# Two minimum checks on VectorE in place of one, and a new order of the opening's queues

## The chip, the cores and the metric

The kernel runs on one core of a Trainium2 chip. The metric is the device time of one execution in microseconds (us), from the first instruction to the last.

## What is computed

A gated scan with complex decay over 768 steps (4 batches, 8 heads of 48 channels), then a token-mixing and a channel MLP, then a layer norm with another MLP:

```python
mag = np.sqrt(a_re * a_re + a_im * a_im)
scale = np.minimum(mag, 0.999) / (mag + 1e-06)
ar, ai = a_re * scale, a_im * scale
for t in range(S):
    new_re = ar * S_re - ai * S_im
    new_im = ar * S_im + ai * S_re
    S_re, S_im = new_re + kv, new_im          # kv = k[t] outer v[t]
    y[:, :, t] = np.einsum('bhd,bhde->bhe', q[:, :, t], S_re)
...
h = np.maximum(x.transpose(0, 2, 1) @ w_tok1, 0.0) @ w_tok2
u = x + h.transpose(0, 2, 1)
x = u + np.maximum(u @ w_ch1, 0.0) @ w_ch2
...
out = x + np.maximum(layer_norm(x, g_ln) @ w2_ch1, 0.0) @ w2_ch2
```

## The kernel before

The scan is done by tiles of 128 steps: six tiles (n = 0 to 5) for each of four batches, 24 in all. For a tile, the logarithm of the decay and its angle are summed over the steps, and q and k are multiplied by the sums' exponentials and sines. These products are the tile's `hats` (L1250, VectorE: `hat(n, 0)` with the cosine, `hat(n, 1)` with the sine). Six DMAs per tile, three for each hat, lay them out anew as `rows` (`lay_rows(n, r)`, L554, issued by SP), and TensorE works from the rows.

The preparation goes by units `u`: units 0, 1 and 2 are pairs of tiles (768 columns), the later ones single tiles (384 columns). ScalarE does `log_re` (L723), `square` (L711), `inverse_re`, `log_abs2`, `inverse_mag`, `square_eps`, `log_eps`, `grow_q`, `shrink_k`, `angle`, `abs_of_turns`, `cosine` (L797), `sine`, and loads a table of functions at each `use_logs` and `use_turns`. VectorE does `abs2` (L1145), `ratio0`, `inverse_check`, `ratio_step`, `log_step`, `log_scan` (L1181), `half_turn` (L1190), `offset_turns`, `sum_turns` (a scan, L1204), `round_turns` (L1215), `wrap`, `carry_turns`, `grown_qk` (L1237) and the hats.

TensorE's order for tiles 0 to 5: `turn_k` (L1669, first use of the tile's rows), `scores` (L1681), fillers `keep_busy` (L1661), `turn_k` and fillers again, `mix_down` of the tile before (L395 to L397), `outputs` (L1699, L1703), `chunk_state` (L1716). Before tile 0 stand 34 fillers that wait for the first hat. VectorE's `mask` (L1262) stands between `scores` and `outputs`; `keep_khat`, `keep_x` and `round_x` of ScalarE and `rest_x`, `add_state` of VectorE take the results on. After tile 5 comes `mix_tokens(0)`, and from then on MLP work of one batch is laced with the tiles of the next.

All this holds only while no `a_re` is too small. So four checks, one for each batch of `a_re` (`looked[i]`, 128 x 2304), are counted into a flag. In tile 0 TensorE waits for `count_flags` (VectorE), adds the counts up over the partitions (L1847) and only then goes on to `outputs(0, 0)`; after `keep_flag` ScalarE and VectorE branch on the flag to `rest`, or to a slow path. Three of the checks are `look(i)` on ScalarE (a Relu with a sum kept beside it, L844), one is `least(0)` on VectorE (a reduction to the minimum, L1279). `looked[0]` and `looked[1]` lie where the hats of tile 2 go, `looked[2]` and `looked[3]` in `x_u`, where the rows of tile 2 go.

Every engine's queue is an order written out by hand, and so is SP's of the loads: `load_a`, `load_qk`, `load_v` (the inputs of unit or tile), `load_look` (the checks), `load_piece` (a piece of the weights), `lay_rows`. `round_piece(n)` on ScalarE and `rest_piece(n)` on VectorE (L392) split a piece of the weights into a rounded part and its remainder.

## Time and profile before

| | us |
|---|---|
| median of 3 runs | 858.55 (858.37 to 859.13) |
| profiled execution, time | 857.82 |
| profiled execution, span | 856.0 |
| TensorE busy | 816.2 (95%) |
| TensorE's weight loads busy | 767.9 (90%) |
| VectorE busy | 468.1 (55%) |
| ScalarE busy | 413.7 (48%) |

The shares are means over the whole execution. Within the first 100 us VectorE and ScalarE are busy for nearly all of the time, and TensorE does no real work for the first 41 us; later it is the other way round. The granted clock of TensorE is 1.00 of full speed throughout.

### The profile page before, as it was taken

The numbers are of one execution on the slowest core, as the hardware profiler recorded it, in microseconds if no ns is written. First come the engines' busy times: TensorE is split into PE (matmuls) and PEld (weight loads), VectorE is DVE, ScalarE is ACT, GpSimd is POOL, SyncE is SP. The second block draws the span as 40 slices with busy tenths as digits, with TensorE's granted clock in tenths as the row PEclk, the third lists the DMA queues.
The fourth block names the chain that finished last, engine by engine and source line by source line (L and its number), as shares of the span: only waits on it lengthen the run. The fifth ranks groups of instructions, "written<-read, shape, count | busy, mean of one in ns | idle before, by whom it ended". The sixth has DMA issues, their size and how long they took to land.

```text
span 856.0 us, 15990 instructions
## 1 busy us (share of the span) xinstructions
PE 816.2 (95%) x6686; PEld 767.9 (90%) x6686; DVE 468.1 (55%) x781; ACT 413.7 (48%) x728; POOL 26.5 (3%) x39
## 2 busy tenths in 40 slices
PE   0599899999999999999999999999999999999998
PEld 0498899999999999999999999999999899999997
DVE  7998988877667778667724541431322222232212
ACT  8989887777577766576742421321121211112110
POOL 1011001000010000000000000000000000000000
PEclk9999999999999999999999999999999999999999
DMA  9999665555444545243527100000102011010101
GB/s 360 232 157 228 166 144 95 110 140 112 65 73 115 112 84 139 57 84 67 108 24 249 56 1 1 1 1 0 38 1 93 1 37 57 1 37 1 38 1 39
DMA packets 46700, 71.14 MB, mean 83 GB/s; under 512 B 5024, under 2 KB 38048, under 8 KB 46112
## 3 DMA queue, kind: packets, MB, share of 16 engines
q1 hardware_dynamic: 46624, 70.09, 34.5%
q8 instruction: 53, 0.87, 0.5%
q14 instruction: 23, 0.19, 0.1%
HBM read 42.86 MB, written 8.26 MB: 60 GB/s over the span
## 4 chain that ended last, share of the span: by engine, by line
PE 55%; DMA 1%; DVE 1%; SPq 0%; issue 0%; ACT 0%
PE bank L395 17%; PE bank L397 17%; PE bank L396 17%; PE bank L1777 1%; PE bank L1681 1%; DMA rows<-hats 1%; PE bank L1699 0%; PE bank L1703 0%; PE bank L1669 0%; SPq L554 0%; PE bank L1716 0%; DVE turned_x L1401 0%; PE bank L1830 0%; DVE hats L1250 0%; DVE qk_t L1237 0%; DVE x_u L1342 0%
## 5 line engine op out<-in xcount | busy, mean ns | idle before, releaser
L861 ACT ACTIVATE hidden<-bank 128x384 fp32r<-128x384 f32 (+1 forms) x144 | 75.5, 524 | 270.6 <-PE bank L397 270.6
L1326 DVE SCALAR_TENSOR_TENSOR hidden<-bank,hidden 128x384 fp32r<-128x384 f32 (+1 forms) x144 | 85.9, 596 | 203.6 <-ACT hidden L861 203.6
L397 PE MATMUL bank<-ch,hidden 128*128 128x384 f32 x480 | 161.3, 336 | 0.0
L395 PE MATMUL bank<-ch,hidden 128*128 128x384 f32 x480 | 161.1, 336 | 0.0
L396 PE MATMUL bank<-ch,hidden 128*128 128x384 f32 x480 | 160.7, 335 | 0.0
L395 PE MATMUL bank<-turned_x,ch 128*128 128x384 f32 x288 | 102.1, 355 | 0.3 <-DVE hidden L1326 0.3
L397 PE MATMUL bank<-turned_x,ch 128*128 128x384 f32 x288 | 96.9, 336 | 0.0
L396 PE MATMUL bank<-turned_x,ch 128*128 128x384 f32 x288 | 96.8, 336 | 0.0
L395 PEld LDWEIGHTS bank<-ch,hidden 128*128 128x128 f32 x480 | 90.1, 188 | 3.1 <-DVE hidden L1326 0.5
L396 PEld LDWEIGHTS bank<-ch,hidden 128*128 128x128 f32 x480 | 90.1, 188 | 2.1
L397 PEld LDWEIGHTS bank<-ch,hidden 128*128 128x128 f32 x480 | 90.1, 188 | 0.0
L395 PEld LDWEIGHTS bank<-turned_x,ch 128*128 128x128 f32 x288 | 54.2, 188 | 1.8 <-DVE hidden L1326 0.7
L396 PEld LDWEIGHTS bank<-turned_x,ch 128*128 128x128 f32 x288 | 54.2, 188 | 0.0
L397 PEld LDWEIGHTS bank<-turned_x,ch 128*128 128x128 f32 x288 | 54.1, 188 | 0.0
L861 ACT ACTIVATE turned_x<-bank 128x512 fp32r<-128x512 f32 x24 | 14.3, 597 | 81.0 <-PE bank L397 80.9
L1262 DVE TENSOR_TENSOR scratch<-bank,causal 128x512 f32<-128x512 f32 x48 | 32.4, 684 | 36.4 <-PE bank L1681 36.1
L1661 PE MATMUL bank<-ident_r 128*128 128x512 f32 x68 | 20.9, 441 | 31.8 <-DVE hats L1250 31.8
L1326 DVE SCALAR_TENSOR_TENSOR turned_x<-bank,turned_x 128x512 fp32r<-128x512 f32 x24 | 16.6, 691 | 59.4 <-ACT turned_x L861 59.4
L1681 PE MATMUL bank<-rows 96*128 96x128 f32 x352 | 47.2, 278 | 0.0
L1699 PE MATMUL bank<-v_t,scratch 128*64 128x48 f32 x768 | 43.7, 224 | 0.0
L1661 PEld LDWEIGHTS bank<-ident_r 128*128 128x128 f32 x68 | 13.2, 210 | 33.9 <-issue 31.8
L395 PE MATMUL bank<-tok,ch1b 128*128 128x512 f32 x108 | 43.5, 403 | 0.0
(180 smaller groups left out, 1646.2 us busy)
## 6 DMA issues: line engine op xcount, KB each, us to landing
rows<-hats SPq DMA_DIRECT2D x120, 128.5 KB, 4.6
a_t<-in_a_rows_dram SPq DMA_DIRECT2D x18, 384.0 KB, 5.3
qk_t<-in_qk_rows_dram SPq DMA_DIRECT2D x18, 384.0 KB, 5.5
v_t<-in_v_cols_dram SPq DMA_DIRECT2D x24, 192.0 KB, 5.3
plain_ch<-in_moe_w_ch_dram SPq DMA_DIRECT2D x6, 768.0 KB, 7.6
out_dram<-x_u SPq DMA_DIRECT2D x24, 192.0 KB, 2.0
x_kept_dram<-x_u SPq DMA_DIRECT2D x18, 192.0 KB, 3.2
x_u<-x_kept_dram SPq DMA_DIRECT2D x18, 192.0 KB, 3.3
```

Source lines behind the costliest of these rows:

```text
L395: nc.tensor.matmul(ps, lhs_h, rhs_h, start=first, stop=False, skip_group_check=True)
L396: nc.tensor.matmul(ps, lhs_h, rhs_l, start=False, stop=False, skip_group_check=True)
L397: return nc.tensor.matmul(ps, lhs_l, rhs_h, start=False, stop=final, skip_group_check=True)
L861: nc.scalar.activation(hid_parts(m)[0], hid_bank(m), ACT.Relu).then_inc(hidden_rounded, 1)
L1262: nc.vector.tensor_tensor(masked[:, part * 512:(part + 1) * 512].rearrange("p (h t) -> p h t", h=HB), scored(n, part)[:, :].rearrange("p ( ...
L1326: nc.vector.scalar_tensor_tensor(out=lo, in0=hid_bank(m), scalar=0.0, in1=hi.bitcast(F32), op0=ALU.max, op1=ALU.subtract).then_inc(hidden_ ...
L1661: nc.tensor.matmul(filler_ps[:, :], ident_r[:, :], ident_r[:, :].unsqueeze(1).to_broadcast([P, 4, P]), start=True, stop=True)
L1681: last = nc.tensor.matmul(scored(n, part)[:, g * P:(g + 1) * P], rows_of(n)[:, part * HB + g, P:2 * P], rows_of(n)[:, part * HB + g, 0:P], ...
L1699: last = nc.tensor.matmul(y_ps[lo:lo + P // 2, cols], masked[:, h * P + lo:h * P + lo + P // 2], v_head(n, h), start=True, stop=n % NT == 0)
L1777: last = nc.tensor.transpose(turn2_ps[n % 2][:, st * P:(st + 1) * P], xn[q % 2][:, st, ct * P:(ct + 1) * P], ident[:, :])
```

## The change

The check of `a_re`: batches 0 and 1 stay with `look` on ScalarE, batches 2 and 3 go to `least` on VectorE. `least` is no longer a reduction but a TENSOR_SCALAR that writes its input back in place (the minimum with 3e38) and keeps the running minimum in an accumulator. `lay_rows(2, r)` waits for both minima as well, and `sum_turns(0)` for the constants.

The orders of SP, ScalarE and VectorE from the start to tile 8 are written anew. The opening of SP and of VectorE, and the places of `rest` that the prediction speaks of (those of ScalarE's opening too):

```diff
-    SUMMED = 3
+    SUMMED = 2
+    MAG_HUGE = 3.0e38
@@ lay_rows
                 sp.wait_ge(hats_done, 2 * n + r + 1)
+                if n == 2:
+                    sp.wait_ge(minima_done, LOOKS - SUMMED)
@@ SP, before
-            load_a(0) load_a(1) load_v(0) load_v(1) load_v(2) load_look(0) load_piece(1) load_qk(0)
-            load_v(3) load_look(1) load_a(2) load_piece(0) load_qk(1) load_look(2) load_look(3) load_a(3)
-            lay_rows(0, 0) lay_rows(0, 1) lay_rows(1, 0) lay_rows(1, 1) lay_rows(2, 0) lay_rows(2, 1)
-            load_qk(2) lay_rows(3, 0) load_v(4) lay_rows(3, 1) load_a(4) lay_rows(4, 0) lay_rows(4, 1)
-            lay_rows(5, 0) lay_rows(5, 1) load_qk(3) load_piece(2) load_piece(3) load_v(5) load_piece(4) load_a(5)
-            lay_rows(6, 0) lay_rows(6, 1) wait_rows(sp, NT - 1) load_piece(5) ...
@@ SP, after
+            load_a(0) load_a(1) load_piece(0) load_v(0) load_qk(0) load_look(0) load_look(1) load_v(1)
+            load_a(2) load_look(2) load_v(2) load_look(3) load_qk(1)
+            lay_rows(0, 0) lay_rows(0, 1) lay_rows(1, 0) lay_rows(1, 1) load_v(3) load_qk(2)
+            lay_rows(2, 0) load_a(3) lay_rows(2, 1) lay_rows(3, 0) lay_rows(3, 1) load_v(4) load_a(4) load_v(5) load_qk(3)
+            lay_rows(4, 0) lay_rows(4, 1) load_a(5) lay_rows(5, 0) lay_rows(5, 1)
+            load_piece(1) load_piece(2) load_piece(3) load_piece(4) wait_rows(sp, NT - 1) load_piece(5)
+            lay_rows(6, 0) lay_rows(6, 1) ...
@@ ScalarE's opening, before
-            log_re(0) square(0) inverse_re(0) log_re(1) square(1) inverse_re(1)
-            log_abs2(0) inverse_mag(0) square_eps(0) log_eps(0) use_turns() angle(0) angle(1) use_logs()
-            grow_q(0) log_abs2(1) inverse_mag(1) shrink_k(0) square_eps(1) log_eps(1)
-            log_re(2) inverse_re(2) square(2) grow_q(1) shrink_k(1) use_turns() abs_of_turns(0) cosine(0)
-            decay(0) sine(0) look(0) decay(1) abs_of_turns(1) round_piece(act, 0) look(1) cosine(1) look(2)
-            angle(2) keep_khat(0, 0) decay(2) sine(1) use_logs() log_abs2(2) keep_khat(0, 1)
@@ ScalarE's opening, after
+            log_re(0) square(0) inverse_re(0) square(1) log_re(1) inverse_re(1) use_turns() angle(0) use_logs()
+            log_abs2(0) inverse_mag(0) square_eps(0) log_eps(0) log_abs2(1) round_piece(act, 0)
+            inverse_mag(1) square_eps(1) log_eps(1) grow_q(0) shrink_k(0) use_turns() abs_of_turns(0) cosine(0)
+            angle(1) decay(0) sine(0) use_logs() grow_q(1) log_re(2) inverse_re(2) decay(1) look(0) square(2) look(1)
+            keep_khat(0, 0) shrink_k(1) use_turns() abs_of_turns(1) keep_khat(0, 1) cosine(1) angle(2) decay(2) sine(1)
@@ least
-                nc.vector.tensor_reduce(least_re[:, i:i + 1], looked[SUMMED + i], AX.X, ALU.min).then_inc(minima_done, 1)
+                nc.vector.tensor_scalar(looked[SUMMED + i], looked[SUMMED + i], MAG_HUGE, MAG_HUGE, ALU.min, ALU.min,
+                                        accum_out=least_re[:, i:i + 1]).then_inc(minima_done, 1)
@@ VectorE's opening behind ratio_step(1), before
-            log_step(0) log_scan(0) half_turn(0) sum_turns(0) round_turns(0) wrap(0) half_turn(1) carry_turns(0)
-            offset_turns(1) sum_turns(1) log_step(1) log_scan(1) grown_qk(0) abs2(2) ratio0(2) round_turns(1) wrap(1)
-            hat(0, 0) inverse_check(2) hat(0, 1) hat(1, 0) least(0) ratio_step(2) hat(1, 1) grown_qk(1)
-            rest_piece(dve, 0) hat(2, 0) carry_turns(1) mask(0, 0) count_flags() mask(0, 1) half_turn(2) hat(2, 1)
-            keep_flag() hat(3, 0) hat(3, 1) offset_turns(2)
@@ VectorE's opening behind ratio_step(1), after
+            half_turn(0) sum_turns(0) round_turns(0) wrap(0) log_step(0) log_scan(0) rest_piece(dve, 0)
+            log_step(1) carry_turns(0) log_scan(1) grown_qk(0) hat(0, 0) half_turn(1) offset_turns(1) least(0)
+            hat(0, 1) sum_turns(1) round_turns(1) hat(1, 0) hat(1, 1) least(1) wrap(1)
+            ratio0(2) inverse_check(2) ratio_step(2) mask(0, 0) mask(0, 1) grown_qk(1) carry_turns(1)
+            count_flags() hat(2, 0) keep_flag() abs2(2) half_turn(2) hat(2, 1)
@@ VectorE's rest(), tiles 1 to 5, before
-                add_state(0) rest_x(0) mask(1, 0) mask(1, 1) sum_turns(2) abs2(3) log_step(2) log_scan(2)
-                add_state(1) rest_x(1) round_turns(2) wrap(2) mask(2, 0) mask(2, 1) grown_qk(2) hat(4, 0)
-                carry_turns(2) ratio0(3) inverse_check(3) hat(4, 1) ratio_step(3) add_state(2) rest_x(2)
-                mask(3, 0) mask(3, 1) half_turn(3) hat(5, 0) sum_turns(3) hat(5, 1) ...
@@ VectorE's rest(), tiles 1 to 5, after
+                mask(1, 0) rest_x(0) add_state(0) hat(3, 0) mask(1, 1) offset_turns(2) hat(3, 1)
+                sum_turns(2) round_turns(2) log_step(2) log_scan(2) rest_x(1) mask(2, 0) add_state(1) wrap(2)
+                mask(2, 1) grown_qk(2) hat(4, 0) carry_turns(2) ratio0(3) inverse_check(3) ratio_step(3) hat(4, 1)
+                rest_x(2) add_state(2) mask(3, 0) abs2(3) half_turn(3) mask(3, 1) hat(5, 0) hat(5, 1) ...
```

(Calls that stand on a line each in the code are put side by side here.) In the rest of `rest`, `round_piece(act, 1)` goes behind `keep_khat(5, 0)`; `round_piece(act, 5)` and `round_piece(act, 3)` go ahead of `round_u(0, 0)`, and `rest_piece(dve, 5)` behind `mask(6, 0)`; `sum_turns(4)`, `wrap(4)` and `grown_qk(4)` go in among `add_mixed` and `rest_u` of batch 0. TensorE's program is not changed.

## Rows read from the trace of the kernel before

**Rows 1.** What TensorE waited for, 0 to 150 us: total, times, longest.
```profile
PE bank L1661 <- DVE hats L1250: 31.8, 1, 31.8
PE bank L395 <- DVE turned_x L1284: 1.8, 1, 1.8
```

**Rows 2.** Timeline of TensorE: start, duration (us), instruction, idle time before it.
```profile
31.85 9.86 PE L1661 MATMUL bank<-ident_r 128*128 128x512 f32 x34 [31.85 <-DVE hats L1250]
...
45.30 0.19 PE L1847 MATMUL bank<-ones_col,bad 128*1 128x1 f32 x2
...
47.30 0.55 PE L1669 MATMUL bank<-ident,rows 96*128 96x96 f32 x4
...
54.99 0.55 PE L1669 MATMUL bank<-ident,x_u 96*128 96x96 f32 x4
...
62.84 0.55 PE L1669 MATMUL bank<-ident,rows 96*128 96x96 f32 x4
...
71.48 0.55 PE L1669 MATMUL bank<-ident,rows 96*128 96x96 f32 x4 [0.89 <-DMA rows<-plain_hidden]
```

**Rows 3.** VectorE grouped by line, 4 to 50 us: busy us, mean ns, idle before.
```profile
L1204 DVE TENSOR_TENSOR_SCAN plain_ch<-plain_ch 128x768 f32<-128x768 f32 x2 | 3.5, 1758 | 0.1
...
L1145 DVE TENSOR_TENSOR plain_ch<-plain_ch 128x768 f32<-128x768 f32 x3 | 2.9, 955 | 2.9 <-ACT plain_ch L711 2.9
...
L1279 DVE TENSOR_REDUCE least_re<-x_u 128x1 f32<-128x2304 f32 x1 | 2.5, 2546 | 0.0
L1262 DVE TENSOR_TENSOR scratch<-bank,causal 128x512 f32<-128x512 f32 x3 | 2.1, 686 | 0.2 <-PE bank L1681 0.2
...
L392 DVE TENSOR_TENSOR tok<-plain_tok,tok 128x1536 fp32r<-128x1536 f32 x1 | 1.8, 1753 | 0.0
...
L1190 DVE TENSOR_SCALAR plain_ch<-plain_ch 128x768 f32<-128x768 f32 x3 | 1.6, 545 | 0.0
```

**Rows 4.** Timeline of VectorE, 27 to 68 us.
```profile
27.54 0.95 DVE L1145 TENSOR_TENSOR plain_ch<-plain_ch 128x768 f32<-128x768 f32 x1
28.41 0.95 DVE L1151 TENSOR_TENSOR plain_ch<-plain_ch 128x768 f32<-128x768 f32 x1
...
30.74 0.96 DVE L1250 TENSOR_TENSOR hats<-plain_ch 128x768 f32<-128x768 f32 x1
...
32.49 0.95 DVE L1250 TENSOR_TENSOR hats<-plain_ch 128x768 f32<-128x768 f32 x1
...
43.60 0.14 DVE L1425 TENSOR_SCALAR step_low<-least_re 128x1 f32<-128x1 f32 x1
...
61.74 0.96 DVE L1250 TENSOR_TENSOR plain_hidden<-plain_ch 128x768 f32<-128x768 f32 x1
...
63.70 0.96 DVE L1250 TENSOR_TENSOR plain_hidden<-plain_ch 128x768 f32<-128x768 f32 x1
...
67.17 0.35 DVE L1190 TENSOR_SCALAR scratch<-scratch 128x384 f32<-128x384 f32 x1
```

**Rows 5.** ScalarE grouped by line, 4 to 50 us.
```profile
L711 ACT ACTIVATE plain_ch<-plain_ch 128x1536 f32<-128x1536 f32 x3 | 4.4, 1472 | 0.2 <-DMA plain_ch<-in_a_pairs_dram 0.2
L844 ACT ACTIVATE plain_turned<-plain_turned,floor_bias 128x2304 f32<-128x2304 f32 x2 | 4.4, 2206 | 0.0
...
L723 ACT ACTIVATE plain_ch<-plain_ch 128x768 f32<-128x768 f32 x3 | 2.5, 837 | 0.8 <-DMA plain_ch<-in_a_pairs_dram 0.8
```

**Rows 6.** Timeline of ScalarE, cosine(0).
```profile
29.77 0.94 ACT L797 ACTIVATE plain_ch<-plain_ch,half_pi 128x768 f32<-128x768 f32 x1
```

**Rows 7.** Timeline of SP's DMA issues: rows of tiles 0, 2 and 4.
```profile
31.79 3.89 SPq L554 DMA_DIRECT2D rows<-hats  x6
...
42.79 5.03 SPq L554 DMA_DIRECT2D x_u<-plain_turned  x6
...
62.79 3.78 SPq L554 DMA_DIRECT2D rows<-plain_hidden  x6
```

**Rows 8.** DMA issues, 47 to 47.8 us: median us to landing.
```profile
x_u<-plain_turned SPq DMA_DIRECT2D x2, 128.5 KB, 6.4
```

More of the change, by code:

```diff
@@ L964, in rest @@
                 square(4)
+                use_turns()
+                round_turns(3)
                 keep_khat(4, 1)
-                inverse_re(4)
+                abs_of_turns(3)
+                cosine(3)
+                sine(3)
+                keep_x(4, slow)
+                decay(6)
+                round_x(4)
+                keep_khat(5, 0)
+                round_piece(act, 1)
+                angle(4)
+                use_logs()
                 log_abs2(4)
-                decay(6)
-                keep_x(4, slow)
-                round_x(4)
+                keep_khat(5, 1)
                 inverse_mag(4)
@@ L1093, in _ @@
             log_eps(0)
-            use_turns()
-            angle(0)
-            angle(1)
-            use_logs()
-            grow_q(0)
             log_abs2(1)
+            round_piece(act, 0)
             inverse_mag(1)
-            shrink_k(0)
             square_eps(1)
             log_eps(1)
-            log_re(2)
-            inverse_re(2)
-            square(2)
-            grow_q(1)
-            shrink_k(1)
+            grow_q(0)
+            shrink_k(0)
             use_turns()
@@ L1111, in _ @@
             cosine(0)
+            angle(1)
             decay(0)
             sine(0)
-            look(0)
-            decay(1)
+            use_logs()
+            grow_q(1)
+            log_re(2)
+            inverse_re(2)
+            decay(1)
+            look(0)
+            square(2)
+            look(1)
+            keep_khat(0, 0)
+            shrink_k(1)
+            use_turns()
             abs_of_turns(1)
-            round_piece(act, 0)
-            look(1)
+            keep_khat(0, 1)
             cosine(1)
-            look(2)
             angle(2)
-            keep_khat(0, 0)
             decay(2)
             sine(1)
-            use_logs()
-            log_abs2(2)
-            keep_khat(0, 1)
             act.wait_ge(flag_set, 1)
@@ L1497, in rest @@
                 add_mixed(0, 2)
[L1498 to L1499 removed]
+                sum_turns(4)
                 add_mixed(0, 3)
@@ L1615, in _ @@
             wrap(0)
-            half_turn(1)
+            log_step(0)
+            log_scan(0)
+            rest_piece(dve, 0)
+            log_step(1)
             carry_turns(0)
-            offset_turns(1)
-            sum_turns(1)
-            log_step(1)
             log_scan(1)
             grown_qk(0)
-            abs2(2)
-            ratio0(2)
-            round_turns(1)
-            wrap(1)
-            hat(0, 0)
-            inverse_check(2)
-            hat(0, 1)
-            hat(1, 0)
-            least(0)
-            ratio_step(2)
-            hat(1, 1)
-            grown_qk(1)
-            rest_piece(dve, 0)
-            hat(2, 0)
-            carry_turns(1)
-            mask(0, 0)
-            count_flags()
-            mask(0, 1)
+            hat(0, 0)
+            half_turn(1)
+            offset_turns(1)
+            least(0)
+            hat(0, 1)
+            sum_turns(1)
+            round_turns(1)
+            hat(1, 0)
+            hat(1, 1)
+            least(1)
+            wrap(1)
+            ratio0(2)
+            inverse_check(2)
+            ratio_step(2)
+            mask(0, 0)
+            mask(0, 1)
+            grown_qk(1)
+            carry_turns(1)
+            count_flags()
+            hat(2, 0)
+            keep_flag()
+            abs2(2)
             half_turn(2)
             hat(2, 1)
-            keep_flag()
-            hat(3, 0)
-            hat(3, 1)
-            offset_turns(2)
             dve.wait_ge(flag_set, 1)
```

244 lines of the change are left out of this document (120 added, 124 removed).

## The prediction

> **What bounds the kernel now.** I read the list of what TensorE waits for first. In the first 150 us it waits once for long, 31.8 us, for the first `hat` (L1250) of VectorE; after that only 1.8 us before `mix_down` of tile 5 [rows 1] and 0.9 us for the rows of tile 4 [rows 2]. TensorE's timeline shows the rest: fillers from 31.85 for 9.86 us, then the flag's matmul at 45.30, and the rows of tiles 1, 2, 3 and 4 are first used at 47.30, 54.99, 62.84 and 71.48 [rows 2]. Between these starts TensorE has no gap but those above, so a tile is 7.7 to 7.9 us of TensorE's own work, fillers among them. What comes after the opening is fed in time. So the end of the kernel moves by as much as the opening tiles move, and the question is what each of them waits for.
>
> VectorE is the engine behind it. From its first real work, which waited 2.9 us for the first squares [rows 3], to `count_flags` at 43.60 [rows 4] it stands still for only 0.2 us. Its instructions overlap slightly: two of 0.95 us start 0.87 apart (27.54, 28.41) [rows 4], so I charge each 0.08 less than its duration.
>
> **The change, part by part.**
> *The check.* `least` was one TENSOR_REDUCE of 2.546 us [rows 3]; now there are two TENSOR_SCALARs with a running minimum, and ScalarE does two `look`s of 2.206 us instead of three [rows 5]. No row shows VectorE with an accumulator. The same instruction without one takes 0.545 us over 768 columns [rows 3] and 0.35 over 384 [rows 4], 0.195 for 384 more; over 2304 that is 0.545 + 4 x 0.195 = 1.33. That is the lower bound. The upper bound is the reduction's 2.55. On ScalarE an accumulator costs nothing in rate: 0.837 over 768 [rows 5], and 2.206 over 2304 is 2.64 times that, for three times the columns. The form nearest to the new one is the one-input TENSOR_SCALAR, so I take 1.35 of the queue each, with a short read of the result. What decides is whether VectorE keeps the doubled rate while it accumulates.
> The Trainium skill (VectorE: DVE Perf Modes, The perf-mode tier table) gives f32 tensor_scalar twice the rate of tensor_reduce; the rows without accumulator agree (0.545 for 768 against 2.546 for 2304). Its section Two Vector instructions with no wait between them says that an accumulating operation is two instructions, the second a read of the accumulator; no VectorE row here shows it.
>
> *The first hats.* Ahead of `hat(0,0)` VectorE loses `half_turn(1)`, `offset_turns(1)`, a scan (1.758), `abs2(2)`, `ratio0(2)` (0.95 each), `round_turns(1)` and `wrap(1)`: with queue times 0.47 + 0.26 + 1.68 + 0.87 + 0.87 + 0.59 + 0.87 = 5.6. It gains `rest_piece(0)` (1.753, so 1.67) [rows 3]. Net 3.9: `hat(0,0)` moves from 30.74 [rows 4] to about 26.8. ScalarE must have `cosine(0)` ready. It was at 29.77 [rows 6]; ahead of it go `log_re(2)`, `inverse_re(2)`, `grow_q(1)`, `shrink_k(1)`, `angle(1)` (about 0.8 each of queue, from 0.837), `square(2)` (1.38 of 1.472) and 0.3 of waiting; `round_piece(0)`, a copy as wide as that square, comes in (1.38) [rows 5]. Net 4.1, so 25.7 and done at 26.6: in time. The fillers start with `hat(0,0)` and end at 31.85 + 9.86 - 4.0 = 37.6. `hat(0,1)` (32.49 before [rows 4]) stands behind `half_turn(1)`, `offset_turns(1)` and one `least`: 26.8 + 0.87 + 0.75 + 1.35 = 29.8, 2.7 earlier. Its row DMAs were issued by 31.79 + 3.89 [rows 7] = 35.7, so now by 33; they land before the fillers end. TensorE starts on tile 0 about 4 us earlier.
>
> *The flag.* But `outputs(0,0)` is queued behind the flag's matmul, and that behind `count_flags`. Before, `count_flags` (43.60, three small operations) was done at 44.0 and TensorE came to it at 45.30. Now TensorE arrives at 41.3 and VectorE's sum decides: 43.60, less 0.2 idle, less `abs2(2)` 0.87 and `hat(2,0)` 0.87 (both now behind it), plus `mask(0,1)` 0.60 (from 0.686 [rows 3]; it stood behind `count_flags`, now ahead), less the old reduction 2.47, plus 2 x 1.35 = 42.5. With 0.4 for the three operations and 0.15 to reach TensorE the matmul starts at 43.1: 2.2 earlier than 45.30. TensorE idles 1.8 us there, where it had no gap. Behind the flag everything on TensorE's queue moves by 2.2: tile 1 is reached at 45.1 (its rows landed about 43).
>
> *Rows of tile 2.* `hat(2,0)` goes behind the flag and `hat(2,1)` behind `abs2(2)` and `half_turn(2)`, done at about 43.8 and 46.2; the new wait of `lay_rows(2,0)` on the minima ends long before (about 36). Its six DMAs were issued from 42.79 to 47.82 [rows 7], the last landing 6.4 later [rows 8], at 53.6 against a use at 54.99. Now the last is issued at 48.0; `load_v(3)`, `load_qk(2)` and `load_a(3)` (192, 768 and 384 KB) come in front of it on SP and the DMA engines, but the rows of tiles 0 and 1 have started 3 to 4 us earlier and are out of the way. Landing: 53. TensorE could use it at 52.8. Gain here 2.0.
>
> *Rows of tiles 3 to 5.* `hat(3,0)` and `hat(3,1)` now come after the flag branch, but tile 3's row DMAs are issued by 52.8, landed by 60 and used at 60.9. Tile 4 is the late one: `hat(4,0)` and `hat(4,1)` were at 61.74 and 63.70 [rows 4], rows issued from 62.79 to 66.57 [rows 7], used at 71.48 after the 0.9 wait. I followed VectorE's new list from `count_flags` (42.5) to `hat(4,1)`: the same scans, masks and products, plus `hat(2,0)`, `abs2(2)`, `half_turn(2)`, `hat(2,1)`, less `abs2(3)`, `mask(0,1)`; `hat(4,0)` comes at 60.1 and `hat(4,1)` at 62.4, 1.3 to 1.7 earlier. The `qk` of the next unit is loaded earlier than before and is no longer in their way on the DMA engines. Rows landed at 69.6; TensorE would be free at 68.7. Gain 1.8, the 0.9 wait stays. Tile 5's hats come 1 to 2 us earlier by the same list, TensorE-bound again.
>
> *Mixing and MLP.* `load_piece(1)` moves behind the rows of tile 5 (about 71.5, landing 78), `round_piece(1)` is due at 78.6, `mix_tokens` at 86.4: covered. `round_piece(3)` and `round_piece(5)` now stand ahead of `round_u(0,0)`; they take the idle time in front of it (ScalarE ready about 93.6, TensorE's transposes about 93.5). `sum_turns(4)`, `wrap(4)`, `grown_qk(4)` replace `rest_piece(5)` between the sums: even. If one of these covers is gone, its price is one copy, 1.4 on ScalarE or 1.7 on VectorE. The 1.8 wait before `mix_down` of tile 5 is the chain `outputs`, `keep_x`, `round_x`, `rest_x`, and stays.
>
> **The sum.** -2.2 at the flag, +0.2 for tile 2, +0.2 for tile 4: -1.8.
>
> **The rivals.**
> A. *The accumulator halves the rate.* Each `least` 2.55 instead of 1.35: +2.4 at `count_flags`. The flag's matmul would start at 45.5, +0.2 against before, `hat(2,1)` and the unit 2 chain behind it come 0.7 to 1.2 later than before, tile 4's rows too. Result +0.7: slower. It decides from about 2.3 us each. For it: the reduction, the only row that keeps a value across the columns on VectorE, runs at the single rate; against it: ScalarE's rows. Chance 0.16. The skill speaks for it too: Vector Engine (DVE) Microarchitecture Reference, Points that are easy to get wrong, says that five or more stages can't be packed for twice the rate; two minima and an accumulator come near it. No row here shows it.
> B. *The order gives more.* If tile 2's rows are in time and those of tile 4 by more than I reckon, the 0.9 wait goes too: -2.2 - 0.9 = -3.1. For it: VectorE and ScalarE lose 2.2 us of `look`. Chance 0.24.
> C. *The rows' DMAs take it back.* From 36 us on the row DMAs of four tiles follow each other closely (each last landing 6.4 after its issue [rows 8]); `load_qk(2)` and `load_a(3)` in front of tile 2's cost 768 and 384 KB. If tile 2 or 4 lands where it did: -0.6. Chance 0.16.
> D. An order in `rest` that holds one engine for another (`log_step(3)`, `log_step(4)` stand behind late ScalarE steps): +2.5, chance 0.06.
> My forecast (-1.2 to -2.5) keeps 0.38.
>
> **The numbers.** The profiled execution took 857.82 us; its span of 856.0 becomes 854.2. The median of the runs is 0.73 above the profiled one: 858.55 - 1.8 = 856.75. The measurement can tell 0.2%, 1.7 us, and the forecast lies at that bound: of its 0.38 I give 0.24 to faster, with nearly all of B: 0.47. Slower by 1.7 needs D or a longer A: 0.08. The rest 0.45. The range reaches from B's 855.2, less 0.4, to A's 859.3: 854.8 to 859.3.
>
> **What would show it.** In the changed kernel's profile: `least` at 1.3 to 1.4 each (2.5 is A); `hat(0,0)` at 26.8; the flag's matmul at 43.1 with a new wait of TensorE of 1.8 in front of it, released by VectorE; tile 1 at 45.1, tile 2 at 53.0 with at most 0.3 of waiting for rows; `hat(4,1)` at 62.4, tile 4 at 69.6. A `least` above 2, or waits of TensorE for rows above 1 us in all, would make the prediction wrong.

## The result and the profile after

The changed kernel took 867.83 us (median of 4 runs, 864.79 to 869.57) against 858.46 us for the kernel before (4 runs, 858.21 to 859.13): ratio 1.0089, 95% interval 1.0057 to 1.0121. It is slower by some 9 us, where 856.7 was forecast, and outside the range. The profiled execution took 868.16 us, its span is 866.0.

TensorE's timeline of the changed kernel, to be laid beside [rows 2]:

```profile
29.06 10.54 PE L1667 MATMUL bank<-ident_r 128*128 128x512 f32 x34 [29.06 <-DVE hats L1254]
...
46.39 0.19 PE L1853 MATMUL bank<-ones_col,bad 128*1 128x1 f32 x2 [3.12 <-DVE bad L1434]
...
48.39 0.55 PE L1675 MATMUL bank<-ident,rows 96*128 96x96 f32 x4
...
56.30 0.88 PE L1722 MATMUL bank<-v_t,scratch 128*32 128x48 f32 x48 [0.80 <-issue]
57.77 0.55 PE L1675 MATMUL bank<-ident,x_u 96*128 96x96 f32 x4 [0.59 <-DMA x_u<-plain_turned]
...
65.45 0.55 PE L1675 MATMUL bank<-ident,rows 96*128 96x96 f32 x4
...
74.09 0.55 PE L1675 MATMUL bank<-ident,rows 96*128 96x96 f32 x4 [0.88 <-DMA rows<-plain_hidden]
...
76.11 1.05 PE L1687 MATMUL bank<-rows 96*128 96x128 f32 x7 [0.44 <-issue]
...
85.47 0.33 PE L1722 MATMUL bank<-v_t,scratch 128*32 128x48 f32 x8 [3.00 <-issue]
85.73 0.90 PE L1675 MATMUL bank<-ident,x_u 96*128 96x96 f32 x4
...
97.71 0.41 PE L396 MATMUL bank<-turned_x,tok 128*128 128x384 f32 x1 [1.83 <-DVE turned_x L1289]
```

The loss comes in four portions. The fillers start 2.8 us earlier, but the flag's matmul 1.1 later, behind a wait of 3.12 us. Tile 2 is reached 2.8 late: 0.80 before `chunk_state(1)` and 0.59 for the rows of tile 2 are new. Tile 4 is reached 2.6 late, tile 5 at 85.73 in place of 79.46, 6.3 late, because TensorE stops twice inside tile 4 with nothing named that it waits for: for 0.44 us nine matmuls into `scores(4)`, for 3.00 us with eight matmuls of `chunk_state(4)` left. The last portion stands between 85.73 and 97.71, where `mix_down` of tile 5 is reached 9.5 late. The kernel before at the same two places:

```profile
79.46 0.55 PE L1669 MATMUL bank<-ident,x_u 96*128 96x96 f32 x4
...
88.24 0.41 PE L395 MATMUL bank<-turned_x,tok 128*128 128x384 f32 x1 [1.83 <-DVE turned_x L1284]
```

The windows of the changed kernel name this portion (stretch and width in us; busy time and number of instructions of TensorE's matmuls, its weight loads, VectorE, ScalarE and GpSimd; granted clock; DMA share; GB/s):

```profile
82.00:84.00 2.00, 0.47 (x33) 0.34 (x24) 1.99 (x4) 0.89 (x4) 0.00 (x0) 1.00 1.06 388
84.00:86.00 2.00, 0.53 (x10) 0.46 (x10) 0.51 (x2) 0.00 (x0) 0.00 (x0) 0.94 1.05 387
86.00:88.00 2.00, 2.00 (x12) 2.00 (x12) 0.86 (x2) 1.33 (x2) 1.09 (x1) 0.50 1.05 383
...
90.00:92.00 2.00, 2.00 (x9) 1.60 (x9) 1.79 (x3) 1.13 (x3) 0.00 (x0) 0.50 1.13 138
92.00:94.00 2.00, 2.00 (x15) 1.62 (x15) 1.06 (x2) 1.68 (x4) 0.00 (x0) 0.86 1.14 139
```

After 3.00 us without work TensorE is granted half of its clock (the level of 1.2 GHz) from 86 to 92, and 0.86 from 92 to 94. Six us at half speed are 3 us of work lost, and tile 5 lost 3.2: 11.98 us from its start to `mix_down`, 8.78 before. Behind that hardly anything is lost: from the first matmul of tile 6 (101.28 before, 110.79 in the changed kernel) to the end of the span are 754.7 and 755.2 us, and 754.4 to 755.7 in every profiled run below. So the whole difference arises in the first 110 us.

VectorE's timeline, beside [rows 4]:

```profile
27.95 0.96 DVE L1254 TENSOR_TENSOR hats<-plain_ch 128x768 f32<-128x768 f32 x1 [0.19 <-ACT plain_ch L800]
...
29.50 2.55 DVE L1283 TENSOR_SCALAR_CACHE_REDUCE x_u<-x_u 128x2304 f32<-128x2304 f32 x1
31.97 0.08 DVE L1283 DVE_READ_ACCUMULATOR x_u<-x_u 128x1 f32 x1
31.97 0.95 DVE L1254 TENSOR_TENSOR hats<-plain_ch 128x768 f32<-128x768 f32 x1
...
36.84 2.55 DVE L1283 TENSOR_SCALAR_CACHE_REDUCE x_u<-x_u 128x2304 f32<-128x2304 f32 x1
...
46.18 0.16 DVE L1434 TENSOR_REDUCE bad<-step_low 128x1 f32<-128x4 f32 x1
```

Each check takes 2.55 us and a read of 0.08, as long as the old reduction of 2.546 [rows 3]. `count_flags` ends at 46.3.

ScalarE's timeline, beside [rows 6]:

```profile
8.53 1.48 ACT L714 ACTIVATE plain_ch<-plain_ch 128x1536 f32<-128x1536 f32 x1 [1.19 <-DMA plain_ch<-in_a_pairs_dram]
...
26.99 0.94 ACT L800 ACTIVATE plain_ch<-plain_ch,half_pi 128x768 f32<-128x768 f32 x1
...
48.98 0.31 ACT L823 ACTIVATE hats<-plain_ch 128x3 f32<-128x3 f32 x2 [2.10 <-issue]
```

`cosine(0)` comes at 26.99, where 25.7 was reckoned: `square(1)` now stands ahead of `log_re(1)` and waits 1.19 us for the load of unit 1. At the branch ScalarE stands for 2.10 us until the flag is there.

SP's DMA issues around tile 4, and what was under way from 83 to 84 us (packets, MB, share of the 16 engines; q1 carries the kernel's own transfers, q8 brings instructions):

```profile
71.76 4.29 SPq L557 DMA_DIRECT2D x_u<-plain_ch  x6
76.10 0.60 SPq L564 DMA_DIRECT2D plain_tok<-in_moe_w_tok_dram  x1
76.74 4.94 SPq L564 DMA_DIRECT2D plain_ch<-in_moe_w_ch_dram  x4
```

```profile
q1 hardware_dynamic: 192, 0.37, 98.9%
q8 instruction: 1, 0.02, 7.0%
```

A block of instructions, one packet of 0.02 MB, comes in while the DMA engines are full with the weights. The execution has 53 such packets, one for every 126 of TensorE's 6686 matmuls with their weight loads, and the two stops stand 126 matmuls apart, as places where a new block begins would. In the same view of half-microsecond stretches it is seen in 73.0 to 73.5 and in 83.0 to 83.5, each time 2.0 to 3.1 us before a stop ends (76.11, 85.47). In the kernel before the blocks of this stretch come between 69 and 70, 74 and 75, and 82 and 83, and there is no such stop.

### The profile page after: what moved, and what is told of

It is laid out like the page before. It is cut to its first block, busy times and chain, and to the rows that moved or that the text cites. A ratio compares the mean times of both kernels' runs of the same rounds, so it can differ in the third digit from the quotient of the medians.

```text
span 866.0 us, 15993 instructions
## 1 busy us (share of the span) xinstructions
PE 820.9 (95%) x6686; PEld 771.4 (89%) x6686; DVE 471.0 (54%) x784; ACT 411.8 (48%) x726; POOL 26.8 (3%) x39
## 4 chain that ended last, share of the span: by engine, by line
PE 54%; DMA 1%; DVE 1%; SPq 0%; issue 0%; ACT 0%
PE bank L396 17%; PE bank L398 17%; PE bank L397 17%; PE bank L1783 1%; PE bank L1687 1%; DMA rows<-hats 1%; PE bank L1705 0%; PE bank L1709 0%; PE bank L1675 0%; SPq L557 0%; PE bank L1722 0%; DVE turned_x L1406 0%; PE bank L1836 0%; DVE hats L1254 0%; DVE qk_t L1241 0%; DVE x_u L1347 0%
## 5 line engine op out<-in xcount | busy, mean ns | idle before, releaser
L396 PE MATMUL bank<-turned_x,ch1b 128*128 128x512 f32 x108 | 43.3, 401 | 0.0
```

The lines of the kernel that those rows point to most:

```text
L396: nc.tensor.matmul(ps, lhs_h, rhs_h, start=first, stop=False, skip_group_check=True)
```

## The experiments

All times are medians; the ratio is that to the kernel before, run beside them (its medians there were 859.66, 859.46, 859.77, 860.57 and 860.64). It comes from all the runs and need not be the quotient of two medians. The changed kernel itself has only the four runs above, from another set, so a difference between it and a run below is sure only where the intervals of the ratios lie apart. Each kernel was profiled once: a start or a stop in the table is that of one execution. T4 and T5 are the starts of tiles 4 and 5 in the profile (before 71.48 and 79.46), "stops" those inside tile 4 that name no other engine.

| run | us | ratio (95%) | flag | T4 | stops | T5 |
|---|---|---|---|---|---|---|
| e1 changed, no accumulator | 862.57 | 1.0029 (1.0006 to 1.0051) | 43.66 | 70.59 | 1.21, 2.78 | 82.77 |
| e2 changed, two reductions | 868.37 | 1.0073 (1.0039 to 1.0107) | 46.25 | 75.86 | 1.29, 2.69 | 88.05 |
| e4 changed, weights spread | 865.35 | 1.0059 (1.0033 to 1.0086) | 46.66 | 73.78 | 1.29, 1.89 | 85.14 |
| e5 changed, three looks | 865.04 | 1.0047 (1.0026 to 1.0068) | 44.80 | 73.05 | 1.45, 0.98 | 85.24 |
| e7 before, one more bulk copy | 862.34 | 1.0025 (1.0009 to 1.0040) | 45.85 | 72.33 | none | 80.16 |
| e8 before, two checks | 864.93 | 1.0067 (1.0042 to 1.0092) | 47.01 | 75.61 | 0.17 | 83.73 |
| e9 changed, weights late | 866.91 | 1.0083 (1.0066 to 1.0101) | 46.56 | 75.10 | 1.11 | 84.27 |
| e10 e9, no accumulator | 862.60 | 1.0027 (1.0006 to 1.0049) | 43.97 | 70.91 | 1.11 | 80.07 |
| e11 e8, no accumulator | 859.87 | 1.0003 (0.9976 to 1.0030) | 46.45 | 72.69 | 2.81 | 83.61 |
| e12 e8, 5 fillers | 863.74 | 1.0037 (1.0018 to 1.0056) | 46.46 | 75.10 | none | 84.41 |
| e13 changed, 11 fillers | 865.00 | 1.0057 (1.0039 to 1.0074) | 46.21 | 73.38 | 2.68 | 87.05 |
| e14 e5, old queue of SP | 871.28 | 1.0141 (1.0123 to 1.0159) | 48.33 | 76.53 | 3.91 | 88.86 |
| e16 changed, shifted | 864.16 | 1.0042 (1.0016 to 1.0067) | 46.60 | 75.38 | none | 83.20 |
| e17 e1, shifted | 860.71 | 1.0014 (0.9993 to 1.0034) | 44.16 | 72.09 | none | 79.90 |
| e18 before, shifted | 859.68 | 0.9998 (0.9977 to 1.0018) | 46.55 | 73.26 | none | 80.95 |
| e19 e5, shifted | 863.05 | 1.0036 (1.0019 to 1.0054) | 44.85 | 78.48 | none | 86.30 |
| e20 e17, a(3) first | 861.20 | 0.9993 (0.9965 to 1.0021) | 44.09 | 75.95 | none | 83.76 |
| e21 e20, keys first | 861.17 | 1.0003 (0.9975 to 1.0030) | 43.29 | 72.63 | none | 80.44 |

**The price of the checks.** Three runs change only the operation or the number of looks.

e1, the two checks without the accumulator; `least_re` is written once by GpSimd, so the minima of batches 2 and 3 are not looked at:

```diff
-                nc.vector.tensor_scalar(looked[SUMMED + i], looked[SUMMED + i], MAG_HUGE, MAG_HUGE, ALU.min, ALU.min,
-                                        accum_out=least_re[:, i:i + 1]).then_inc(minima_done, 1)
+                nc.vector.tensor_scalar(looked[SUMMED + i], looked[SUMMED + i], MAG_HUGE, MAG_HUGE, ALU.min, ALU.min).then_inc(minima_done, 1)
```

> The changed kernel with the accumulator of both least operations left out (the one-input minimum alone, its result not used: the minima of batches 2 and 3 are not checked). Theory A (what goes wrong is the price of the accumulator): each least takes 1.33 us instead of 2.55, the flag's matmul starts at 44.0 instead of 46.39, tile 2 comes by 2.4 us or more earlier, and the time falls to 858 or below. Theory B (two separate losses: the late flag, some 2.6 us by tile 4, and TensorE's stop of 3.0 us within chunk_state(4) with the lower clock behind it, some 7 us, which comes from four pieces of weights queued together in front of TensorE's instructions): the first 2.4 us go, the stop stays, and the time is 863 to 867.

e2, each check as the old reduction: `nc.vector.tensor_reduce(least_re[:, i:i + 1], looked[SUMMED + i], AX.X, ALU.min)`.

> The changed kernel with both least operations as the old TENSOR_REDUCE. Both theories: the reduction took 2.546 us before and the new form takes 2.546 plus a short read, so this is the changed kernel again, 864 to 870, the flag's matmul at 46.2 to 46.4. A time 1 us or more away from that would mean that the form (the write-back of 2304 columns, or the port it uses) costs something beside its duration.

e5, `SUMMED = 3`: `look(2)` behind `look(1)` on ScalarE, and no `least(1)`.

> The changed kernel with three looks on ScalarE and one least on VectorE (in its new form), all orders as changed otherwise. VectorE gets 2.55 us back ahead of count_flags, ScalarE loses 2.2 ahead of keep_khat(0, 0). Theory A: time 858 or below, tile 2 at 55. Theory B: the flag's matmul at 44 to 45, tile 2 at 55 to 56, then the stop of about 3 us and the lower clock as in the changed kernel: 863 to 867.

e1's TensorE, and one of its two checks on VectorE:

```profile
43.66 0.19 PE L1853 MATMUL bank<-ones_col,bad 128*1 128x1 f32 x2 [1.34 <-DVE bad L1434]
...
45.66 0.55 PE L1675 MATMUL bank<-ident,rows 96*128 96x96 f32 x4
...
70.59 0.55 PE L1675 MATMUL bank<-ident,rows 96*128 96x96 f32 x4 [0.38 <-DMA rows<-plain_hidden]
...
82.51 0.33 PE L1722 MATMUL bank<-v_t,scratch 128*32 128x48 f32 x8 [2.78 <-issue]
```

```profile
28.64 1.35 DVE L1284 TENSOR_SCALAR x_u<-x_u 128x2304 f32<-128x2304 f32 x1
```

Without the accumulator each check takes 1.35 us, as the prediction had it, and the flag comes at 43.66, 2.7 us before the changed kernel's, and tile 4 at 70.59, 0.9 earlier than in the kernel before. The prediction had 43.1 and 69.6. The time falls by 5.3 us (ratios 1.0089 and 1.0029). e2 equals the changed kernel within its spread: a running minimum beside a one-input operation costs what a reduction costs. But e1 is still slower than before, where theory A had 858; the stops in tile 4 stay (1.21 and 2.78), as theory B had it. e5 has the amount of checking that the kernel before had, three looks and one check of 2.54 us on VectorE, so it shows what the new orders do by themselves: 1.0047, some 4 us slower, although its flag comes 0.5 us earlier (44.80). It has stops of 1.45 and 0.98 in tile 4, and a granted clock of 0.58 from 46 to 48 behind a wait of 1.70 at the flag. So another cause stands beside the accumulator.

**The checks in the old orders.** e8 makes the change of the check alone in the kernel before (`SUMMED = 2`, the new `least`, `look(2)` dropped, `least(1)` behind `hat(1, 1)`); e11 is e8 without the accumulator; e12 is e8 with five fillers more ahead of the flag's matmul.

```diff
             hat(1, 1)
+            least(1)
             grown_qk(1)
```

> The kernel before with nothing changed but the check: two least operations in the new form on VectorE, the second behind hat(1, 1); two looks on ScalarE; the wait of lay_rows(2) on the minima. All orders as before. Theory A (the single-rate accumulator on the engine that sets the opening is a loss by itself): count_flags 2.6 us later, at 46.2, the flag's matmul at 46.6 instead of 45.3, tile 2 later by 1.5 to 2.5 us, the time +1 to +2.5. Rival: ScalarE's 2.2 us pay for it, the time stays within 0.5 of before.

> The kernel before with two checks on VectorE as two-input-constant TENSOR_SCALAR operations without an accumulator (the minima of batches 2 and 3 are not looked at; a constant written by GpSimd stands in least_re), in the old orders and queues. Theory (the accumulator's single rate, 2.55 us a look where 1.35 was forecast, is what the two checks cost in the old orders): the flag's matmul at 44.8 to 45.6, T1 at 47.3, 858 to 860.5 us, ratio to the kernel before 0.998 to 1.001. Rival (an added operation in the row of hats costs by its place, whatever its rate): flag at 46.3 or later, 863 us or more.

```diff
                 if n == 0:
+                    for i in range(5):
+                        keep_busy()
                     pe.wait_ge(flag_counted, 3)
```

> The kernel before with two checks with the accumulator in the old orders, and five more filler matmuls on TensorE ahead of the flag's matmul (some 1.3 us, the wait that stood there). Theory (TensorE's wait ahead of the flag is followed by a granted clock under 0.9, which stretches the first tile): T1 at 49.0 to 49.6 in place of 51.01, 862 to 863.5 us in place of 864.9. Rival (the clock falls whatever TensorE does there, or the stretch is a wait for another engine): T1 above 50.5, within 0.7 us of 864.9.

e8 loses 5.5 us (1.0067) with every old order kept, where 1 to 2.5 were expected, and reaches tile 2 at 59.57, 4.6 late, where 1.5 to 2.5 were expected. e11 loses nothing (1.0003, though its interval reaches from 2 us faster to 2.6 slower). So what e8 pays is the accumulator's rate, 1.3 us of waiting at the flag and what follows: a wait of 1.30 for ScalarE's L831 at 49.58, and a granted clock of 0.86 from 50 to 60. In e12 the fillers took the wait at the flag away and the clock was 1.00 from 40 to 75; tile 1 was reached at 49.85 (51.01 in e8), neither in the theory's 49.0 to 49.6 nor in the rival's "above 50.5", since the wait of 1.30 stayed. But then e12 waited 2.12 us for the rows of tile 4, the clock was 0.66 from 75 to 80, and tile 5 was reached at 84.41, later than in e8. The two profiled executions took 863.79 and 863.80, and the medians' 1.2 us lie within the spread of six and seven runs. So e12 doesn't show what the clock behind the flag costs in the end.

e11's flag was at 46.45, where 44.8 to 45.6 was expected. It was late because the fillers began at 32.36 and took 10.50 us. And its profiled run, 863.20, the second slowest of its ten, shows with the old orders the stop that until then only the new ones had shown:

```profile
79.82 0.72 PE L1720 MATMUL bank<-v_t,scratch 128*32 128x48 f32 x37
83.35 0.33 PE L1720 MATMUL bank<-v_t,scratch 128*32 128x48 f32 x8 [2.81 <-issue]
83.61 0.55 PE L1673 MATMUL bank<-ident,x_u 96*128 96x96 f32 x4
```

It is the same instruction, eight matmuls before the end of `chunk_state(4)`. Its block came between 80 and 81 us, where the kernel before had it between 74 and 75, although tile 4 was only 1.2 us later and SP issued its DMAs within 1.2 us of the same times. So the stop doesn't belong to the new orders as such.

**The bulk loads.** e4 loads piece 1 with the first loads and spreads the others; e9 loads it there too and holds pieces 2 to 5 and `load_a(5)` back behind the rows of tile 6; e10 is e9 without the accumulator. e7 goes the other way: the kernel before with one copy of 768 KB more in front of its pieces.

```diff
+            sp.dma_start(x2_kept_dram[B - 1, 0:4], v_cols[0:4]).then_inc(spare_loaded, 16)
             load_piece(2)
```

> The changed kernel with SP's loads of weight pieces spread: piece 1 at the end of the first loads, piece 2 alone behind the rows of tile 5, pieces 5, 3 and 4 behind the rows of tile 6. The check stays as changed. Theory B: no stop within chunk_state(4), TensorE's granted clock 1.00 from 80 to 95 us, the time 860.5 to 862 (before plus the 2.6 us of the late flag and tile 2). Theory A: the late flag is the cause and the stop follows from it, so the time stays at 864 or above.

> The changed kernel, check included, with nothing but row DMAs between the loads of unit 3's qk and the rows of tile 6: piece 1 with the first loads, load_a(5) and pieces 2, 5, 3, 4 behind the rows of tile 6. Theory B (TensorE's stops within scores(4) and chunk_state(4) come from bulk loads that its instruction loads have to share the DMA engines with): both stops gone or below 0.3 us, granted clock 1.00 until 90 us, time 860.5 to 862. Rival C: the stops come from the row DMAs themselves (the rows of tiles 4 and 5 now follow each other without a gap) and stay at 1 us or more; time 864 or above.

> The quiet kernel with the accumulator left out as in the first experiment (the minima of batches 2 and 3 are not checked). If both causes are as in theory B they add up: flag at 43.7, tile 4 at 70.6, no stops, the time 857 to 858.5, at or below the kernel before. If the stops stay (rival C): 862 to 863.

> The kernel before with one more load of 768 KB behind load_qk(3), at 74.4 us, so that four bulk loads follow each other as in the changed kernel (a copy within HBM, of inputs to a place that nothing reads). Theory B: a stop of TensorE of 1 to 3 us within or behind tile 4 appears in the kernel before, time +1 to +6. Rival C: no stop, time as before.

Theory B, that the bulk loads make the stops, failed in all four. In e9 and e10 the stop stayed above 1 us without a bulk load near it, as rival C had it. Fewer bulk loads went with a shorter second stop (3.00, then 1.89 in e4 and 1.11 in e9), but not with none, and e9 and e10 then waited 2.17 and 2.14 us for VectorE's L1395 in the mixing of batch 0, which I put down to the pieces that now came late. More of them made no stop in e7: its block came between 75 and 76 us, in time; e7 lost 2.9 us otherwise (1.96 of waiting for `v_t` of tile 5, and a granted clock of 0.70 from 85 to 90 and 0.50 from 90 to 95 behind it). Bulk loads alone don't make the stop; what e7 had and e11 had not is a block that came early.

**Fillers and the old queue.** e13 is the changed kernel with eleven fillers more ahead of the flag's matmul (as e12), e14 is e5 with the list of loads and row stores of the kernel before on SP.

> The changed kernel with eleven more filler matmuls on TensorE ahead of the flag's matmul, which fill the 3.12 us wait there. Theory (waits of TensorE bring lower granted clocks behind them): tiles 1 to 4 as in the changed kernel's profile, no run of the slow end of its range, median 865 to 866.5 us; the stops in tile 4 stay, or move by eleven instructions. Rival (the wait ahead of the flag costs only its own length): 867 to 868.5 us.

> The changed kernel with three looks on ScalarE and one check on VectorE by the same operation (as in e5_three_looks, 865.0 us), and SyncE's queue of loads and row stores as in the kernel before; ScalarE's and VectorE's new orders stay. Theory 1 (TensorE's stops in tile 4 come with the new order of the loads): no stop of over 0.3 us inside tile 4, T5 no more than 7.6 us behind T4, 859 to 861.5 us, if the loads of the opening come no later than they are needed. Theory 2 (they come with the new orders of the engines, or with the times at which TensorE reaches these places): stops of 0.9 us and more as in e5, 864 us or more. Rows 0 could come later than in e5 since the looks stand elsewhere in the queue; that shows at the fillers' start and at the flag.

```profile
73.38 0.39 PE L1675 MATMUL bank<-ident,rows 96*128 96x96 f32 x2 [0.61 <-DMA rows<-plain_hidden]
76.45 0.58 PE L1675 MATMUL bank<-ident,rows 96*128 96x96 f32 x2 [2.68 <-issue]
```

In e13 the stop moved by exactly eleven matmuls: from the ninth of `scores(4)`, the thirteenth of the tile, to the second of `turn_k(4)`. The stops stand at places of TensorE's program. The changed kernel's other stop, at the second place, is gone, and the clock was 0.62 from 75 to 80 and 0.70 from 80 to 85. The median is 2.8 us below the changed kernel's, as expected, but the intervals of the two ratios overlap. Nor can it speak for the clock theory: behind the flag the changed kernel's clock was 1.00 up to 84 us, so there was none to win back. e14 refuted that the new list of loads makes the stop: 3.91 us of it with the old list. It is the slowest run of all, 871.28 us, also because the old list feeds the new orders late (flag at 48.33).

**Shifting the program.** Thirty-two fillers ahead of TensorE's wait for the first hats, where it is idle, put every later place 32 matmuls further back.

```diff
+            for i in range(32):
+                keep_busy()
             pe.wait_ge(hats_done, 1)
```

> The changed kernel with 32 filler matmuls on TensorE ahead of its wait for the first hats, where it has nothing to do; every later place of its program comes 32 matmuls later. Theory (the stops in tile 4 stand at fixed places of the program, where a load of instructions is late behind the row stores and bulk loads): the places move to the tail of tile 3 and the second third of tile 4, the load that is needed in tile 4 is asked for before the bulk, and no stop of over 0.3 us is left between T4 and T5; T5 at 81.5 to 82.7, 862.5 to 865 us. Rival (the stops go with the time, whatever instruction stands there, or the load is late there too): a stop of 1 to 3 us in tile 4 or 5 at another instruction, 866 to 869 us.

> The changed kernel without the accumulator (as e1_no_accumulator, 862.6 us; minima of batches 2 and 3 not looked at) with the same 32 matmuls ahead. Theory: no stop between T4 and T5, T5 at 78.5 to 79.0 (before 79.46), and 857 to 859.5 us, what the prediction had forecast. Rival (the new orders cost apart from the stops): no stop and still 861 us or more, or a stop at another place.

> The kernel before with the same 32 matmuls ahead: the control. Theory: its loads came in time, and one asked for earlier does too; ratio 0.998 to 1.001, perhaps a narrower spread of the runs. Rival (the extra matmuls cost or give something by themselves, such as the clock of the opening or a later load): off by more than 0.2%, to either side; the three others are then read against it.

> The changed kernel with three looks on ScalarE and one check on VectorE (as e5_three_looks, 865.0 us) with the same 32 matmuls ahead; it computes all of the reference. Theory: the stops of 1.45 and 0.98 us go, T5 2 to 2.5 us earlier at some 82.8, 861.5 to 863.5 us. Rival: as for the first run, 864.5 us or more.

```profile
75.38 0.55 PE L1675 MATMUL bank<-ident,rows 96*128 96x96 f32 x4 [0.69 <-DMA rows<-plain_hidden]
...
83.20 0.55 PE L1675 MATMUL bank<-ident,x_u 96*128 96x96 f32 x4
```

In e16 nothing stands between tile 4 and tile 5 any more, 7.8 us apart, as tiles 2 and 3 in [rows 2]. Tile 5 came at 83.20, later than the 82.7 expected, because tile 4 was already 1.3 later than in the changed kernel: the clock was 0.77 from 45 to 50 and 0.89 from 50 to 55, and TensorE waited 0.68 us for GpSimd's state (L686) in tile 2. The median is 3.7 us lower, within what was expected, though the intervals (1.0042 and 1.0089) still overlap. The control e18 shows no effect of the shift itself on the median (0.9998), though its profile has a stop of 0.79 at tile 3. In e19 the profiled run was its slowest (866.32) and had a stop of 2.80 inside `turn_k(3)`, with a granted clock of 0.53 from 70 to 75 behind it; its median is 2.0 below e5's, as expected, but 0.9 of that is the kernel before, which was faster beside e5, and by the ratios (1.0036 and 1.0047) the two can't be told apart. So the stops are not abolished, they are moved. The stops of e18 and e19 stand at the same place, behind the second matmul of `turn_k(3)`: less the 32 fillers it is 126 matmuls ahead of the first place in tile 4, one block earlier. e17, without both costs, is at 1.0014 (0.9993 to 1.0034), which can't be told from no change; the forecast of 857 to 859.5 was missed by 1.2 us.

Laid side by side, the twenty profiles have seventeen stops of 0.4 us or more at such places between 26 and 112 us. In each, a block of instructions comes in 2.0 to 3.3 us before the stop ends (read in stretches of half a microsecond). Where the second place of tile 4 passed without a stop, its block had come some 3 us or more before (4.2 in the kernel before). This is what ties the stops to late blocks. When a block comes differs from execution to execution: counted from the passing of the first place (an estimate, from the start of tile 4, where no stop marks it), the block for the second came 1 to 3 us later in the kernel before, e7, e8, e12 and e13, which don't stop there, and 4 to 8.5 us later in the changed kernel, e1, e2, e4, e5, e9, e10, e11 and e14, which do.

**Where the earlier flag went.** In e17 tile 1 is reached at 46.16 (before 47.30), but tile 2 at 55.67 (before 54.99):

```profile
54.86 0.88 PE L1722 MATMUL bank<-v_t,scratch 128*32 128x48 f32 x48 [1.60 <-issue]
55.67 0.55 PE L1675 MATMUL bank<-ident,x_u 96*128 96x96 f32 x4
```

`chunk_state(1)` waits for `keep_khat(1, 1)` of ScalarE (L832, 54.29), and that stands behind `log_re(3)`, which here waits for the load of unit 3:

```profile
53.13 0.52 ACT L727 ACTIVATE scratch<-a_t 128x384 f32<-128x384 f32 x1 [1.13 <-DMA a_t<-in_a_rows_dram]
```

In e1 the same load landed at 51.6, just when `log_re(3)` was due (51.60), the copy came at 52.76, TensorE waited only 0.58 for it and 0.19 for the rows, and tile 2 was reached at 54.40. So the copy's place behind `log_re(3)` costs some 0.6 us by itself, and the late load the rest.

e20 puts `load_a(3)` ahead of `load_v(3)`, `load_qk(2)` and the rows of tile 2; e21 also puts `keep_khat(1, 1)` ahead of `square_eps(2)`, `log_re(3)` and `log_eps(2)`.

> e17_no_acc_shifted (860.7 us; no accumulator, minima of batches 2 and 3 not looked at) with load_a(3) ahead of load_v(3), load_qk(2) and the rows of tile 2. Theory (the late load of unit 3's a holds ScalarE 1.13 us and TensorE behind it): ScalarE's wait gone, TensorE's 1.60 in front of the state of tile 1 down to 0.5, tile 2 reached at 54.5 to 54.8, 859.3 to 860 us. Rival (the rows of tile 2 then come too late, or another wait takes its place): tile 2 at 55.5 or later, 860.5 us or more.

> The same with keep_khat(1, 1) ahead of square_eps(2), log_re(3) and log_eps(2) on ScalarE. Theory (TensorE's wait there is for that copy alone): no wait ahead of the state of tile 1, tile 2 at 53.9 to 54.2 if its rows have landed, 858.5 to 859.5 us, the full gain of the earlier flag. Rival (what comes behind the copy, or tile 4's rows, takes it back): T2 early but T4 or T5 as in e17, 860 us or more.

```profile
44.09 0.19 PE L1855 MATMUL bank<-ones_col,bad 128*1 128x1 f32 x2 [1.34 <-DVE bad L1434]
...
57.36 0.90 PE L1675 MATMUL bank<-ident,x_u 96*128 96x96 f32 x4 [2.91 <-DMA x_u<-plain_turned]
```

The waits for the load and for the copy went (the latter to 0.38 in e20 and to nothing in e21), and a wait for the rows of tile 2 took their place: 2.91 us in e20, 2.44 in e21. Both took 861.2 us, as the rivals had it, but their intervals are some 2.4 us wide to either side, so it is the profiles that speak for the rivals and not the times; in e21 it was the rows of tile 2 that took the gain back, not those of tile 4. Behind e20's wait the clock was 0.50 from 59 to 63. Tile 2 is reached at 55.67, 57.36 and 55.64 in e17, e20 and e21, whichever of the two transfers comes first, against 54.40 in e1 and 54.99 with the old orders.

## Why the prediction was wrong

**"1.35 of the queue each" for `least`: this step failed.** It measured 2.55 plus a read of 0.08. The value between the bounds was taken from the row of the same instruction without an accumulator; the row that keeps a value across the columns, the reduction, was the right one. That is rival A, which had 0.16. e1 (1.35) and e2 (2.55) show it from both sides. What the Trainium skill says of five or more stages against packing for twice the rate (Vector Engine (DVE) Microarchitecture Reference, Points that are easy to get wrong) would give 2.5 here if the operation takes that many, and the trace agrees, as it does with the read as an instruction of its own; that the number of stages is the reason no run here shows.

**"Result +0.7", rival A's price, was too small.** Its place for the flag was 45.5, and the profile has 46.39. But it reckoned a late flag as a shift, and TensorE's waits at nothing beyond their length. The shift of 1.1 at tile 1 became 2.8 at tile 2 and 9.5 at `mix_down` of tile 5. In the old orders the accumulator costs about 5 us (e8 against e11), in the new ones 5.3 (e1) or, with the weights late, 4.3 (e9 against e10): more than its 2.4 us of VectorE time. With the program shifted the medians differ by 3.5 (e16 against e17), but the intervals overlap.

**`hat(0,0)` "to about 26.8"** measured 27.95. The sum of ScalarE's queue took the 0.3 of waiting for loads as it was, while `square(1)` had moved ahead of `log_re(1)` and met the load of unit 1 (1.19 us); VectorE then waited for ScalarE three times, 0.78 us in all. In e1 that wait is missing, and `hat(0,0)` came at 27.09, 0.3 late. Its flag came 0.56 later than forecast: these 0.3, and two waits of VectorE's masks for TensorE's scores, 0.4 in all, where the prediction had 0.2 taken out.

**"Behind the flag everything on TensorE's queue moves by 2.2" failed too.** In e1 tile 1 was at 45.66, 1.6 earlier; but tile 2 was only 0.6 earlier, by 54.40 against 54.99. The prediction looked at the rows of tile 2 and counted `load_a(3)` there only as a burden on them; it didn't follow the copy that `chunk_state(1)` needs, and which stands on ScalarE behind `log_re(3)` (0.58 us of waiting in e1, 1.60 in e17, where the load of `log_re(3)` was late as well). e20 and e21 show both ways blocked. This is near rival C, which named the rows alone. With the old amount of checking the new orders lose some 4 us (e5), with neither accumulator nor stops they are even with the old ones (e17, 1.0014): in no run do they gain anything.

**Nothing in the prediction had TensorE's own instruction blocks.** "Between these starts TensorE has no gap" was read as "can have none". Taking the stops in tile 4 away gave back 3.7 us by the medians; in the families of e1 and e5 it was 1.9 and 2.0, and by the ratios only 0.0015 and 0.0011, which can't be told from nothing. In the changed kernel's profiled run the stops took 3.4 us, and the granted clock of 0.50 behind the second cost 3 more. The Trainium skill (Runtime: NRT & Kernel Launch, Instruction fetch mechanics) says that the sequencer brings blocks of 16 KiB by its own DMA queue while it executes the one before, mostly hidden; the profile agrees with the size (53 packets, 0.87 MB) and, in the kernel before, with "hidden". In the changed kernel it is not.

**What held.** The order of the first hats: fillers 2.8 us earlier, tile 0 ready long before the flag. The place of the wait: TensorE idle ahead of the flag, released by VectorE, 1.34 where 1.8 was forecast once the accumulator was out. The wait of 1.83 before `mix_down` of tile 5 stayed as said. The covers of the mixing held: behind `mix_down` of tile 5 come the same waits of 0.25 and 0.52 as before, and none for weights.

**The account.** The ratio 1.0089 falls to 1.0029 without the accumulator, to 1.0042 without the stops in tile 4, and to 1.0014 without both. The parts, 0.0060 and 0.0047, add up to more than the 0.0075 of both together, but with intervals of 0.002 to 0.003 to either side that is not clear of noise. The share of the accumulator is shown; that of the stops rests on one profile of each kernel and on a difference of medians at the edge of the spread.

**What stays open.** Why a block comes late. Its request is not in the trace, only its arrival. That an arrival of 5 us later belongs to a request that falls in behind row stores and weights fits e11, e14 and the shorter stops of e4 and e9, and e7 fits only if its request was early enough; it is argued, not shown. e12 and e13 speak against it if the request is made when the place before is passed: SP had issued bulk loads 1.7 us (by estimate) and 0.1 us before that, and the block still came some 3 us later at most. Open too is when the granted clock falls: it was 1.00 behind a wait of 3.12 at the flag in the changed kernel and e4, and 0.50 from 49 to 55 behind one of 3.19 in e9. The kernel before too takes up to 866.91 us in single runs of those that stood beside the experiments, and whether these are the ones with a stop can't be said, since only one run of each kernel was profiled.

## What to carry to other kernels

Price an accumulating operation by the reduction, not by its one-input form, until a row shows otherwise. An earlier start is worth what the next transfer and the next copy in the chain allow: follow each load that is moved to all its users, on every engine, and ask what becomes late next. When TensorE stops with nothing named, look at the instruction queue in the DMA view and shift the program by a few idle matmuls; a stop that moves with the shift, with a block coming in shortly before its end, is a late block.

## What the runs showed of the hardware

- TENSOR_SCALAR_CACHE_REDUCE of 128x2304 f32 took 2.55 us and DVE_READ_ACCUMULATOR 0.08, as long as a TENSOR_REDUCE of the same shape (2.55); TENSOR_SCALAR without the accumulator took 1.35.
- TensorE stopped for 0.2 to 3.9 us at places of its program that stand 126 matmuls and weight loads apart and moved by eleven matmuls when eleven were put in. A block of instructions (one DMA packet of 0.02 MB) came in 2.0 to 3.3 us before the end of each of the seventeen stops of 0.4 us or more.
- Behind a gap of 3.00 us the granted clock was 0.50 for 6 us. Behind the gap of 3.12 at the flag, in the same execution, it stayed at 1.00 from 40 to 50. The length of the gap doesn't decide: at the flag, gaps of 1.70 (e5) and 3.19 us (e9) were followed by clocks of 0.58 and 0.50, gaps of 1.72 (e19) and 3.12 (e4) by 1.00.
- The granted clock in the rows was 1.00 until TensorE had once worked: in the changed kernel its six fillers from 30 to 32 us stand at 1.00, in e16, which had run 32 early ones from 3.86 on, six in the same 2 us stand at 0.50. The fillers ran at the same pace in both, so a recorded 1.00 from before TensorE's first work doesn't tell its pace.
